# Sigmoid by tanh, and the rounding of the gated values moved to ScalarE, in a fused attention and expert kernel

## The chip, the cores and the metric

The kernel runs on one core of a Trainium2 chip, as one launch. The time is that of the device from start to end of the program, in microseconds (us). Of several runs the median is given.

## The reference

Four batches of 576 tokens, 8 heads of 64, so 2304 tokens of width 512. Three stages follow one another: attention with decay, a gated feed-forward layer, and a mixture of 8 experts whose weights P come from 8 rounds of Sinkhorn normalisation.

```python
scores = q @ k.T / 8 + decay ; attn = softmax(causal(scores)) ; x = attn @ v     # per head

g = x @ w_gate                       # 512 x 1536
silu = g * (1.0 / (1.0 + np.exp(-g)))
val = x @ w_val                      # 512 x 1536
x = silu * val @ w_out               # 1536 x 512

P = exp(x @ w_gate2 - max), rows and columns normalised in turn, 8 times
out = sum over e of P[:, e] * (relu(x @ w1[e]) @ w2[e])
```

All of it is float32.

## The kernel before, in words

Matrix products keep float32 accuracy by splitting each operand into a high part (the value rounded by a write to type fp32r) and a low part (value minus high part); a product is then three passes, high by high, high by low and low by high. So every value that goes into a product is first rounded by some engine (`..._hi`) and then subtracted (`..._lo`).

The program has a first stretch with the attention of batch 0 alone; three mixed batches, each with the gated layer of batch i beside the attention of batch i + 1; the gated layer of batch 3 alone (`tail`); and the steps of the experts, which take the rest.

The gated layer of a batch has 12 steps `s` (6 groups of weights by 2 halves of 288 tokens). Each step makes, for `f` = 0 and 1, a gate product G and a value product V of 128 x 288 (12 matmuls each) into PSUM, and then, one step later, four output products Y (6 matmuls each) that are added to x. The path of one block of values:

- ScalarE: sigmoid of G from PSUM to `sigmoid` (L884)
- VectorE: G times sigmoid to `gated_raw` (L1069, called "silu"), V times that, in place (L1074, "value")
- VectorE: cast of `gated_raw` to `gated_hi` (L1080), then `gated_lo` = `gated_raw` - `gated_hi` (L1083)
- TensorE: Y from both, and VectorE adds it to x (L1055, L1058)

In the attention of a head, TensorE computes scores S in four units, VectorE adds the decay and takes the negative maximum (L1002, `neg_max`), ScalarE takes exp (L795), VectorE normalises (L1020), TensorE transposes (T, L1363), ScalarE rounds the transposed (`probs_t_hi`, L803), VectorE subtracts (`probs_t_lo`, L1026), TensorE multiplies by v (P, L1385), ScalarE rounds the result (`xh`, L820) and VectorE subtracts (`xl`, L1039). A transposition waits for its normalised unit, for the `probs_t_lo` of the unit before, and, since it takes a bank of PSUM that P used, for `xl` of the head before. GpSimd computes the decay and the low parts of weights (`g_lo`, L703) and of v (`v_lo`, L746), and ScalarE their high parts (`g_hi`, L830, and `v_hi`, L814).

The order on every engine comes from one list of items (S, T, P, G, V, Y). `walk` goes over it, and at each position does the work of lag 0 for this item, of lag 1 for the item before it, and so on. What has which lag stands in `LAG` (a first number for batch 0's attention alone, a second for all others). `"sigmoid"` has lag 0, `"silu"` and `"value"` lag 1, `"gated_hi"` lag 2, `"gated_lo"` lag 3 in the part that matters here; `"turned_hi"` and `"x_hi"` have lag 0, `"exp"` 1, `"norm"` 2. Each engine works through its own queue in that order, and semaphores do the rest: `s_gp` and `s_vp` for the products, `s_sig`, `s_gs`, `s_hr`, `s_ghh` and `s_ghl` for the five steps of the path above.

```python
for p in range(len(items) + LAGS - 1):
    for lag in range(LAGS):
        if 0 <= p - lag < len(items):
            work(i, lag, *items[p - lag])
```

A table of ScalarE's functions is loaded by an instruction of its own (ACT_TABLE_LOAD) that the compiler puts ahead of a function that the present table lacks.

Of the kernel before, what the change touches and what calls it, by code (L numbers as in the profile page):

```python
# [21 lines left out]
F32 = mybir.dt.float32  # L22
F32R = mybir.dt.float32r
ALU = mybir.AluOpType
ACT = mybir.ActivationFunctionType
# [3 lines left out]
PARTS = 128  # L29
# [31 lines left out]
GC = SEQ // 2  # L61
GF = 2
# [106 lines left out]
def tail():  # L169
# [4 lines left out]
    for k, item in enumerate(gated[:-KT]):  # L174
# [10 lines left out]

LAG = {"exp": (1, 1), "turned_hi": (0, 0), "x_hi": (0, 0), "sigmoid": (0, 0), "qk_hi": (0, 2),
       "v_hi": (1, 1), "g_hi": (0, 1), "gated_hi": (2, 2), "bias": (0, 0),
       "turned_lo": (0, 1), "x_lo": (0, 1), "add": (0, 1), "norm": (2, 2), "k_lo": (3, 3),  # L190
       "silu": (1, 1), "value": (1, 1), "gated_lo": (2, 3), "decay": (1, 1),
# [20 lines left out]
def build(nc, qk, v_main, v_tail, forget, w_gated, w_route, w_expert, out):  # L212
    with ExitStack() as ctx:
        def at(name, offset, shape, dt):
            return nc.alloc_sbuf_tensor_at(name, shape, dt, offset=BASE + offset)

        def sem(name):
            return ctx.enter_context(nc.semaphore(name))
# [9 lines left out]
        o = O_W  # L228
# [17 lines left out]
        o = O_R + 8 * GW  # L246
        GHH = at("gated_hi", o, [PARTS, 2, GF, GC], F32R); o += 8 * GF * GC
# [28 lines left out]
        o = O_SLOT[1] + 4 * TPS * DM  # L276
# [3 lines left out]
        o = O_SLOT[0] + 60 * WP  # L280
# [11 lines left out]
        o = O_S  # L292
# [13 lines left out]
        CS = at("col_stat", o, [PARTS, 3, NE], F32); o += 12 * NE  # L306
        VRAW = at("v_raw", o, [PARTS, NT, HD], F32)
        LT = at("logit_cols", o, [PARTS, NTOK, 2 * NE], F32); o += 4 * NT * HD
        SIG = at("sigmoid", o, [PARTS, GF, GC], F32)
        HR = at("gated_raw", o + 4 * GF * GC, [PARTS, GF, GC], F32)  # L310
        assert BASE + o + 8 * GF * GC <= 229344

# [2 lines left out]
        def bank(b, n=512, off=0):  # L315
            return PS[:, 512 * b + off:512 * b + off + n]
# [8 lines left out]
        RING = 4  # L325
# [21 lines left out]
        s_gv = [sem("gate_value_loaded0"), sem("gate_value_loaded1")]  # L347
        s_go = [sem("gated_out_loaded0"), sem("gated_out_loaded1")]
        s_ghi = sem("g_hi_done"); s_glo = sem("g_lo_done");
        s_gp = sem("gate_product"); s_vp = sem("value_product"); s_sig = sem("sigmoid_done")  # L350
        s_gs = sem("silu_done"); s_hr = sem("gated_done"); s_ghh = sem("gated_hi_done")
        s_ghl = sem("gated_lo_done"); s_yp = sem("gated_out_product"); s_ya = sem("x2_piece_added")

# [32 lines left out]
        def steps(i, s, per, more):  # L386

            return per * GS * i + (per * s + more)
# [5 lines left out]
        def head_exists(i, j):  # L394
            return not (isinstance(i, int) and NH * (i + 1) + j >= HEADS)
# [14 lines left out]
        def behind(i, lag, name):  # L410

            return LAG[name][0 if first_batch(i) else 1] == lag

# [24 lines left out]
        def first_batch(i):  # L438
            return isinstance(i, int) and i < 0
# [342 lines left out]
        def _(act):  # L782
# [5 lines left out]
            def exps(i, j, u):  # L788

                par = j % 2  # L790
                act.wait_ge(s_bias, heads(i, j, NU, u + 1))
                for t in UNITS[u]:
                    r = ROWS[t]
                    p = PRB[0:r, POS[t]:POS[t] + KEYS[t]]
                    last = act.activation(p, p, ACT.Exp, bias=NEGMAX[0:r, par, t:t + 1], scale=-1.0,  # L795
                                          accum_out=PSUMS[0:r, par, t:t + 1])
                last.then_inc(s_exp, 1)

            def turned_hi(i, j, u):

                act.wait_ge(s_pt, heads(i, j, NU, u + 1))
                for dst, src in turned(i, u, PTH):
                    last = act.activation(dst, src, ACT.Copy)  # L803
                last.then_inc(s_pth, 1)

            def qk_hi(i, j):
                act.wait_ge(s_qk, heads(i, j, 32, 32))
                need(act, s_score, heads(i, j, NU, 0))
                act.activation(QKS[:, 0:2, :], QKRAW[:], ACT.Copy).then_inc(s_qkhi, 1)
# [6 lines left out]
            def x_hi(i, j, k):  # L816

                act.wait_ge(s_pv, heads(i, j, 2, k + 1))
                dst, src = x_place(i, j, k, XH)
                act.activation(dst, src, ACT.Copy).then_inc(s_xh, 1)  # L820
# [54 lines left out]
            def work(i, lag, kind, a, b):  # L875
                if kind == "S" and behind(i, lag, "exp"):
                    exps(i, a, b)
                if kind == "T" and behind(i, lag, "turned_hi"):
                    turned_hi(i, a, b)
                if kind == "P" and behind(i, lag, "x_hi"):  # L880
                    x_hi(i, a, b)
                if kind == "G" and behind(i, lag, "sigmoid"):
                    act.wait_ge(s_gp, steps(i, a, GF, b + 1))
                    act.activation(SIG[:, b, :], bank(RING + 2 * b, GC), ACT.Sigmoid).then_inc(s_sig, 1)  # L884

                if (kind, b) == ("S", 3) and head_exists(i, a + 1) and behind(i, lag, "qk_hi"):
                    qk_hi(i, a + 1)
                if (kind, b) == ("T", 0) and behind(i, lag, "v_hi"):
                    v_hi(i, a)
                piece = weight_piece(i, kind, a, b)  # L890
                if piece and behind(i, lag, "g_hi"):
                    g_hi(*piece)
                if lag == 0 and kind == "L" and b == 0:
                    logit_x_hi(a)
                if lag == 0 and kind == "L" and b == 3:
                    logit_copy(a)
                if lag == 0 and kind == "X":
                    x_hi_pieces(a, b)
                if lag == 0 and kind == "W" and b == 0:
                    w_hi(a, 0)  # L900
                if lag == 0 and kind == "W" and b == 1:
                    w_hi(a, 1)
                if lag == 0 and kind == "W" and b == 3:
                    u_hi(a)

            qk_hi(-1, 0)
            batches(act, work)


# [64 lines left out]
        def _(dve):  # L974
# [66 lines left out]
            def work(i, lag, kind, a, b):  # L1041
                if kind == "S" and behind(i, lag, "bias"):
                    bias(i, a, b)
                if kind == "T" and behind(i, lag, "turned_lo"):
                    turned_lo(i, a, b)
                if kind == "P" and behind(i, lag, "x_lo"):
                    x_lo(i, a, b)
                if kind == "Y" and behind(i, lag, "add"):

                    c = a % 2  # L1050
                    at = SEQ * i + GC * c
                    place, y = XR[:, b, at:at + GC], bank(RING + b, GC)
                    dve.wait_ge(s_yp, steps(i, a, KT, b + 1))
                    if a < 2:
                        dve.tensor_copy(place, y).then_inc(s_ya, 1)  # L1055
                    else:
                        dve.wait_ge(s_ya, steps(i, a - 1, KT, b + 1))
                        dve.tensor_tensor(place, y, place, ALU.add).then_inc(s_ya, 1)  # L1058

                if kind == "S" and behind(i, lag, "norm"):  # L1060
                    norm(i, a, b)
                if (kind, b) == ("S", 3) and head_exists(i, a + 1) and behind(i, lag, "k_lo"):
                    k_lo(i, a + 1)
                if kind == "G" and behind(i, lag, "silu"):

                    dve.wait_ge(s_sig, steps(i, a, GF, b + 1))
                    if a > 0:
                        dve.wait_ge(s_ghl, steps(i, a - 1, GF, b + 1))
                    dve.tensor_tensor(HR[:, b, :], bank(RING + 2 * b, GC), SIG[:, b, :], ALU.mult)\  # L1069
                        .then_inc(s_gs, 1)  # L1070
                if kind == "V" and behind(i, lag, "value"):
                    dve.wait_ge(s_gs, steps(i, a, GF, b + 1))
                    dve.wait_ge(s_vp, steps(i, a, GF, b + 1))
                    dve.tensor_tensor(HR[:, b, :], bank(RING + 1 + 2 * b, GC), HR[:, b, :], ALU.mult)\  # L1074
                        .then_inc(s_hr, 1)

                if kind == "V" and behind(i, lag, "gated_hi"):

                    dve.wait_ge(s_hr, steps(i, a, GF, b + 1))
                    dve.tensor_copy(GHH[:, a % 2, b, :], HR[:, b, :]).then_inc(s_ghh, 1)  # L1080
                if kind == "V" and behind(i, lag, "gated_lo"):
                    dve.wait_ge(s_ghh, steps(i, a, GF, b + 1))
                    dve.tensor_tensor(GHL[:, a % 2, b, :], HR[:, b, :], GHH[:, a % 2, b, :].bitcast(F32),  # L1083
                                      ALU.subtract).then_inc(s_ghl, 1)
                if lag == 0 and kind == "L" and b == 1:
                    logit_x_lo(a)
                if lag == 0 and kind == "L" and b == 4:
                    logits_out(a)
                if lag == 0 and kind == "X":
                    x_sums(a, b)  # L1090
                if lag == 0 and kind == "W" and b == 0:
                    w_sums(a)
# [506 lines left out]
```

## Time and profile before

| | |
|---|---|
| median of 3 runs | 2270.21 us (2269.8 to 2271.35) |
| the profiled execution | 2270.36 us, its span 2268.6 us |
| mean granted clock of TensorE | 0.988 of full speed |
| busy, TensorE matmuls | 2206.6 us, 12570 instructions |
| busy, VectorE | 1619.3 us, 3445 |
| busy, ScalarE | 1047.9 us, 1884 |
| busy, GpSimd | 1196.7 us, 977 |

In the rows, PE is TensorE (PEld its weight loads), DVE VectorE, ACT ScalarE, POOL GpSimd; L is a line of the kernel. A group has its line, engine, operation, output and inputs, shapes, the number of instructions, then busy us and mean ns of one, and then the time that the engine sat idle just before them and who ended that. Consecutive instructions of VectorE and ScalarE overlap by a little, so the distance between two starts tells more than one duration. Ends of matmuls are modelled.

### The profile page before, as it was taken

The numbers are of one execution on the slowest core, as the hardware profiler recorded it, in microseconds if no ns is written. First come the engines' busy times: TensorE is split into PE (matmuls) and PEld (weight loads), VectorE is DVE, ScalarE is ACT, GpSimd is POOL, SyncE is SP. The second block draws the span as 40 slices with busy tenths as digits, with TensorE's granted clock in tenths as the row PEclk, the third lists the DMA queues.
The fourth block names the chain that finished last, engine by engine and source line by source line (L and its number), as shares of the span: only waits on it lengthen the run. The fifth ranks groups of instructions, "written<-read, shape, count | busy, mean of one in ns | idle before, by whom it ended". The sixth has DMA issues, their size and how long they took to land.

```text
span 2268.6 us, 34798 instructions
## 1 busy us (share of the span) xinstructions
PE 2206.6 (97%) x12570; PEld 2023.5 (89%) x12570; DVE 1619.3 (71%) x3445; ACT 1047.9 (46%) x1884; POOL 1196.7 (53%) x977
## 2 busy tenths in 40 slices
PE   5799999999999999999999999999999999999999
PEld 4699999999999888888889889898898888988988
DVE  6879889889877677766677666666677666666665
ACT  5667767767733334333343333333443333333332
POOL 6656656656447335454455554544556545445443
PEclk8799999999999999999999999999999999999999
DMA  5333333333231021212212222122122321221221
GB/s 143 92 96 109 111 97 109 112 96 109 75 100 57 29 72 59 75 56 75 72 59 75 91 68 75 56 75 73 58 75 64 95 75 56 75 74 58 75 65 66
DMA packets 142011, 178.58 MB, mean 79 GB/s; under 512 B 10448, under 2 KB 112848, under 8 KB 138768
## 3 DMA queue, kind: packets, MB, share of 16 engines
q1 hardware_dynamic: 141840, 176.36, 25.7%
q8 instruction: 100, 1.64, 0.3%
q14 instruction: 71, 0.58, 0.1%
HBM read 171.53 MB, written 4.79 MB: 78 GB/s over the span
## 4 chain that ended last, share of the span: by engine, by line
PE 83%; DVE 7%; ACT 3%; issue 3%; DMA 2%; POOL 1%; SPq 0%; DVEq 0%; POOLq 0%; ACTq 0%
PE psum L1317 50%; PE psum L1457 30%; PE psum L1385 2%; DMA qk_raw<-qk 1%; PE psum L1363 1%; DVE gated_hi L1080 1%; DVE gated_lo L1083 1%; ACT probs L795 1%; DVE probs_t_lo L1026 1%; DVE probs L1002 1%; DVE qk_split L1033 1%; DVE probs L1020 1%; POOL decay L682 1%; ACT L795 1%; ACT L884 1%
## 5 line engine op out<-in xcount | busy, mean ns | idle before, releaser
L711 POOL TENSOR_TENSOR w_pieces_lo<-w_pieces,w_pieces_hi 128x768 fp32r<-128x768 f32 x192 | 406.5, 2139 | 731.7 <-DVE w_pieces L1129 731.7
L1250 DVE SCALAR_TENSOR_TENSOR acc<-psum,route_p,acc 128x512 f32<-128x512 f32 x516 | 385.6, 748 | 235.5 <-PE psum L1317 235.2
L1317 PE MATMUL psum<-u_hi,hidden_lo 128*128 128x512 f32 x1152 | 457.4, 397 | 0.0
L1317 PE MATMUL psum<-u_lo,hidden_hi 128*128 128x512 f32 x1152 | 455.0, 395 | 0.0
L1457 PE MATMUL psum<-x_pieces_hi,w_pieces_hi 128*128 128x384 f32 x1344 | 449.5, 334 | 0.0
L1457 PE MATMUL psum<-x_pieces_hi,w_pieces_lo 128*128 128x384 f32 x1344 | 449.1, 334 | 0.0
L1317 PE MATMUL psum<-u_hi,hidden_hi 128*128 128x512 f32 x1152 | 448.0, 389 | 0.0
L913 ACT ACTIVATE hidden_hi<-z 128x384 fp32r<-128x384 f32 x288 | 148.9, 524 | 417.7 <-DVE z L1219 208.0
L839 ACT ACTIVATE w_pieces_hi<-w_pieces 128x768 fp32r<-128x768 f32 x192 | 183.4, 955 | 253.3 <-DMA w_pieces<-w_expert 207.0
L1457 PEld LDWEIGHTS psum<-x_pieces_hi,w_pieces_hi 128*128 128x128 f32 x1344 | 252.5, 188 | 23.9
L1457 PE MATMUL psum<-x_sums_lo,w_pieces_hi 128*128 128x384 f32 x768 | 258.2, 336 | 0.0
L1317 PEld LDWEIGHTS psum<-u_hi,hidden_lo 128*128 128x128 f32 x1152 | 215.8, 187 | 45.8
L1457 PEld LDWEIGHTS psum<-x_pieces_hi,w_pieces_lo 128*128 128x128 f32 x1344 | 252.3, 188 | 0.0
L703 POOL TENSOR_TENSOR g_lo<-g_raw,g_hi 128x512 fp32r<-128x512 f32 x144 | 195.8, 1370 | 101.8 <-ACT g_hi L830 101.4
L1317 PEld LDWEIGHTS psum<-u_hi,hidden_hi 128*128 128x128 f32 x1152 | 216.4, 188 | 27.9 <-DVE hidden_lo L1224 0.4
L1317 PEld LDWEIGHTS psum<-u_lo,hidden_hi 128*128 128x128 f32 x1152 | 215.9, 187 | 27.3
L716 POOL TENSOR_TENSOR u_lo<-u_raw,u_hi 128x1024 fp32r<-128x1024 f32 x96 | 231.6, 2412 | 15.9 <-ACT u_hi L843 15.9
L1317 PE MATMUL psum<-xh,g_hi 128*128 128x288 f32 x768 | 232.3, 303 | 6.5 <-DVE x L1058 3.3
L1317 PE MATMUL psum<-xh,g_lo 128*128 128x288 f32 x768 | 226.9, 295 | 0.0
L1317 PE MATMUL psum<-xl,g_hi 128*128 128x288 f32 x768 | 226.8, 295 | 0.0
L1457 PE MATMUL psum<-x_lo,w_pieces_hi 128*128 128x384 f32 x576 | 194.1, 337 | 0.0
L1224 DVE SCALAR_TENSOR_TENSOR hidden_lo<-z,hidden_hi 128x384 fp32r<-128x384 f32 x288 | 171.5, 595 | 18.9 <-ACT hidden_hi L913 18.7
(134 smaller groups left out, 4250.6 us busy)
## 6 DMA issues: line engine op xcount, KB each, us to landing
w_pieces<-w_expert SPq DMA_DIRECT2D x192, 256.0 KB, 3.2
u_raw<-w_expert SPq DMA_DIRECT2D x96, 512.0 KB, 4.7
g_raw<-w_gated SPq DMA_DIRECT2D x24, 1024.0 KB, 5.0
qk_raw<-qk SPq DMA_DIRECT2D x64, 288.0 KB, 4.4
g_raw<-w_gated SPq DMA_DIRECT2D x24, 512.0 KB, 3.7
neg_cum_rows<-neg_cum SPq DMA_DIRECT2D x32, 288.0 KB, 4.6
out<-acc SPq DMA_DIRECT2D x18, 256.0 KB, 3.4
v_raw<-v_main SPq DMA_DIRECT2D x32, 128.0 KB, 2.1
```

The lines of the kernel that those rows point to most:

```text
L682: last = pool.tensor_scalar(DEC[0:r, POS[t]:POS[t] + KEYS[t]], NCB[par][0:r, 0:KEYS[t]], CQH[0:r, par, t:t + 1], INV_SCALE, ALU.add, ALU.mult)
L703: pool.tensor_tensor(GLO[g % 2][:, w], GRAW[g % 2][:, w], GHI[g % 2][:, w].bitcast(F32), ALU.subtract).then_inc(s_glo, 1)
L711: pool.tensor_tensor(WL[n % 2][:, a:b, :], WR[n % 2][:, a:b, :], WH[n % 2][:, a - A22:b - A22, :].bitcast(F32), ALU.subtract).then_inc(s_w ...
L716: pool.tensor_tensor(UL[n % 2][:], UR[n % 2][:], UH[n % 2][:].bitcast(F32), ALU.subtract)\
L795: last = act.activation(p, p, ACT.Exp, bias=NEGMAX[0:r, par, t:t + 1], scale=-1.0, accum_out=PSUMS[0:r, par, t:t + 1])
L839: act.activation(WH[n % 2][:, a - A22:b - A22, :], WR[n % 2][:, a:b, :], ACT.Copy).then_inc(s_wh, 1)
L913: act.activation(hidden(HH, n, f, th), z, ACT.Relu).then_inc(s_hh, 1)
L1224: dve.scalar_tensor_tensor(out=hidden(HL, n, f, th), in0=z, scalar=0.0, in1=hidden(HH, n, f, th).bitcast(F32), op0=ALU.max, op1=ALU.subtract)\
L1250: dve.scalar_tensor_tensor(out=acc, in0=y, scalar=p, in1=acc, op0=ALU.mult, op1=ALU.add)\
L1317: last = pe.matmul(out_ap, a, b, start=start and i == 0, stop=stop and i == len(passes) - 1)
L1385: last = pe.matmul(PS[:, at + q - q0:at + q1 - q0], v, p, start=x == 0, stop=x == len(passes) - 1, skip_group_check=True)
L1457: last = pe.matmul(bank(a, TH), u, v, start=m < 4 and i == 0, stop=i == len(passes) - 1, skip_group_check=True)
```

## The change

Sigmoid(g) is written as (1 + tanh(g/2)) / 2. ScalarE computes tanh with an input scale of 0.5. VectorE's first product becomes (tanh + 1) times G, its second (V times 0.5) times that; both are scalar_tensor_tensor in place of tensor_tensor. The rounding of `gated_raw` to `gated_hi` leaves VectorE and becomes a Copy on ScalarE, at the same lag of 2, with the same semaphores: it waits for the value product and releases `gated_lo`.

```diff
-LAG = {"exp": (1, 1), "turned_hi": (0, 0), "x_hi": (0, 0), "sigmoid": (0, 0), "qk_hi": (0, 2),
+LAG = {"exp": (1, 1), "turned_hi": (0, 0), "x_hi": (0, 0), "tanh": (0, 0), "qk_hi": (0, 2),
...
-                if kind == "G" and behind(i, lag, "sigmoid"):
+                if kind == "G" and behind(i, lag, "tanh"):
                     act.wait_ge(s_gp, steps(i, a, GF, b + 1))
-                    act.activation(SIG[:, b, :], bank(RING + 2 * b, GC), ACT.Sigmoid).then_inc(s_sig, 1)
+                    act.activation(SIG[:, b, :], bank(RING + 2 * b, GC), ACT.Tanh, scale=0.5).then_inc(s_sig, 1)
+
+                if kind == "V" and behind(i, lag, "gated_hi"):
+                    act.wait_ge(s_hr, steps(i, a, GF, b + 1))
+                    act.activation(GHH[:, a % 2, b, :], HR[:, b, :], ACT.Copy).then_inc(s_ghh, 1)
...
                     if a > 0:
                         dve.wait_ge(s_ghl, steps(i, a - 1, GF, b + 1))
-                    dve.tensor_tensor(HR[:, b, :], bank(RING + 2 * b, GC), SIG[:, b, :], ALU.mult)\
-                        .then_inc(s_gs, 1)
+                    dve.scalar_tensor_tensor(out=HR[:, b, :], in0=SIG[:, b, :], scalar=1.0, in1=bank(RING + 2 * b, GC),
+                                             op0=ALU.add, op1=ALU.mult).then_inc(s_gs, 1)
...
-                    dve.tensor_tensor(HR[:, b, :], bank(RING + 1 + 2 * b, GC), HR[:, b, :], ALU.mult)\
-                        .then_inc(s_hr, 1)
-
-                if kind == "V" and behind(i, lag, "gated_hi"):
-
-                    dve.wait_ge(s_hr, steps(i, a, GF, b + 1))
-                    dve.tensor_copy(GHH[:, a % 2, b, :], HR[:, b, :]).then_inc(s_ghh, 1)
+                    dve.scalar_tensor_tensor(out=HR[:, b, :], in0=bank(RING + 1 + 2 * b, GC), scalar=0.5,
+                                             in1=HR[:, b, :], op0=ALU.mult, op1=ALU.mult).then_inc(s_hr, 1)
+
```

How the order moves is shown at one place of the first mixed batch, around the second half of the first head's product with v (its result is `xh` and `xl` of 64x320). On VectorE, before:

```order
L1069 TENSOR_TENSOR gated_raw<-psum,sigmoid 128x288
L1080 CAST gated_hi<-gated_raw 128x288
L1074 TENSOR_TENSOR gated_raw<-psum,gated_raw 128x288
L1083 TENSOR_TENSOR gated_lo<-gated_raw,gated_hi 128x288
L1026 TENSOR_TENSOR probs_t_lo<-psum,probs_t_hi 128x128
L1026 TENSOR_TENSOR probs_t_lo<-psum,probs_t_hi 128x2x128
L1080 CAST gated_hi<-gated_raw 128x288
L1039 TENSOR_TENSOR xl_54<-psum,xh_52 64x320
L1083 TENSOR_TENSOR gated_lo<-gated_raw,gated_hi 128x288
L1002 ISA probs,neg_max<-psum,decay 64x576
```

and of the change, at the same place:

```order
L1073 SCALAR_TENSOR_TENSOR gated_raw<-tanh_half,psum 128x288
L1078 SCALAR_TENSOR_TENSOR gated_raw<-psum,gated_raw 128x288
L1083 TENSOR_TENSOR gated_lo<-gated_raw,gated_hi 128x288
L1030 TENSOR_TENSOR probs_t_lo<-psum,probs_t_hi 128x128
L1030 TENSOR_TENSOR probs_t_lo<-psum,probs_t_hi 128x2x128
L1043 TENSOR_TENSOR xl_54<-psum,xh_52 64x320
L1083 TENSOR_TENSOR gated_lo<-gated_raw,gated_hi 128x288
L1006 ISA probs,neg_max<-psum,decay 64x576
```

Both casts have left VectorE's queue, one of them from directly ahead of `xl`. On ScalarE, before:

```order
L884 ACT_TABLE_LOAD
L884 ACTIVATE sigmoid<-psum 128x288
L803 ACTIVATE probs_t_hi<-psum 128x128
L803 ACTIVATE probs_t_hi<-psum 128x2x128
L830 ACTIVATE g_hi_66<-g_raw_64 128x512
L820 ACTIVATE xh_52<-psum 64x320
L814 ACTIVATE v_hi<-v_raw 128x5x64
L795 ACT_TABLE_LOAD
L795 ACTIVATE probs,prob_sum<-probs,neg_max 64x576
L803 ACTIVATE probs_t_hi<-psum 128x3x128
```

and of the change:

```order
L884 ACTIVATE tanh_half<-psum 128x288
L888 ACTIVATE gated_hi<-gated_raw 128x288
L803 ACTIVATE probs_t_hi<-psum 128x128
L803 ACTIVATE probs_t_hi<-psum 128x2x128
L830 ACTIVATE g_hi_66<-g_raw_64 128x512
L820 ACTIVATE xh_52<-psum 64x320
L814 ACTIVATE v_hi<-v_raw 128x5x64
L888 ACTIVATE gated_hi<-gated_raw 128x288
L795 ACTIVATE probs,prob_sum<-probs,neg_max 64x576
L803 ACTIVATE probs_t_hi<-psum 128x3x128
```

The two table loads are gone, and the two copies stand ahead of `probs_t_hi` and of exp. Over the whole program ScalarE has 98 table loads before and 2 of the change; the instructions of TensorE, GpSimd and the DMA queues are the same in the same order.

## Rows read from the trace of the kernel before

**Rows 1.** The page, part 1: busy us, share of the span, instructions, by engine.

```profile
PE 2206.6 (97%) x12570; PEld 2023.5 (89%) x12570; DVE 1619.3 (71%) x3445; ACT 1047.9 (46%) x1884; POOL 1196.7 (53%) x977
```

**Rows 2.** Windows: PE, PEld, DVE, ACT, POOL busy (instructions), clock, DMA share, GB/s.

```profile
117.00:287.00 170.00, 165.72 (x1241) 161.75 (x1241) 146.96 (x399) 128.82 (x255) 107.30 (x141) 0.99 0.36 106
...
627.00:750.00 123.00, 118.98 (x873) 114.39 (x873) 91.31 (x159) 42.44 (x74) 67.56 (x42) 1.00 0.20 65
```

**Rows 3.** Waits of weight loads and matmuls, 117 to 750: us, times, longest.

```profile
PEld psum L1363 <- issue: 13.5, 32, 1.3
PEld psum L1317 <- POOL g_lo L703: 4.5, 4, 1.2
PEld psum L1317 <- DVE x L1058: 3.2, 3, 2.0
PEld psum L1317 <- DVE neg_max L1002: 2.0, 3, 0.7
PEld psum L1317 <- DVE gated_lo L1083: 1.1, 3, 0.4
PEld psum L1317 <- DVE gated_raw L1074: 0.9, 1, 0.9
...
PE psum L1363 <- DVE xl L1039: 5.1, 6, 1.1
...
PE psum L1363 <- DVE probs_t_lo L1026: 2.7, 3, 0.9
```

**Rows 4.** Groups of instructions by line, whole span.

```profile
L1080 DVE CAST gated_hi<-gated_raw 128x288 fp32r<-128x288 f32 x96 | 62.3, 649 | 0.7
L1083 DVE TENSOR_TENSOR gated_lo<-gated_raw,gated_hi 128x288 fp32r<-128x288 f32 x96 | 76.1, 793 | 0.7
L795 ACT ACT_TABLE_LOAD x48 | 61.6, 1283 | 0.8
L814 ACT ACTIVATE v_hi<-v_raw 128x320 fp32r<-128x320 f32 x32 | 14.9, 466 | 0.1
L1224 DVE SCALAR_TENSOR_TENSOR hidden_lo<-psum,hidden_hi 128x384 fp32r<-128x384 f32 x96 | 53.5, 557 | 81.4 <-ACT hidden_hi L913 81.4
L1215 DVE TENSOR_TENSOR z<-psum,u 128x384 f32<-128x384 f32 x96 | 53.4, 557 | 27.0 <-PE psum L1457 27.0
L1250 DVE SCALAR_TENSOR_TENSOR acc<-psum,route_p,acc 128x512 f32<-128x512 f32 x516 | 385.6, 748 | 235.5 <-PE psum L1317 235.2
L1243 DVE TENSOR_TENSOR acc<-psum,acc 128x512 f32<-128x512 f32 x18 | 12.2, 684 | 3.8 <-PE psum L1317 3.8
```

**Rows 5.** Timeline, VectorE and weight loads near 149: start, us, instruction.

```profile
148.02 0.87 DVE L1080 CAST gated_hi<-gated_raw 128x288 fp32r<-128x288 f32 x1
148.81 0.47 DVE L1039 TENSOR_TENSOR xl<-psum,xh 64x320 fp32r<-64x320 f32 x1
...
149.51 0.31 PEld L1363 LDWEIGHTS psum<-ident,probs 128*128 128x128 f32 x3 [0.82 <-issue]
```

**Rows 6.** Timeline, VectorE, GpSimd and weight loads near 267.

```profile
265.66 1.02 DVE L1080 CAST gated_hi<-gated_raw 128x288 fp32r<-128x288 f32 x1
...
266.97 0.99 DVE L1083 TENSOR_TENSOR gated_lo<-gated_raw,gated_hi 128x288 fp32r<-128x288 f32 x1
...
268.41 0.47 DVE L1039 TENSOR_TENSOR xl<-psum,xh 64x320 fp32r<-64x320 f32 x1
...
265.14 1.37 POOL L703 TENSOR_TENSOR g_lo<-g_raw,g_hi 128x512 fp32r<-128x512 f32 x1
...
269.11 0.31 PEld L1363 LDWEIGHTS psum<-ident,probs 128*128 128x128 f32 x3 [1.29 <-issue]
```

**Rows 7.** Timeline, VectorE and weight loads near 720.

```profile
717.43 1.22 DVE L1080 CAST gated_hi<-gated_raw 128x288 fp32r<-128x288 f32 x1
718.69 1.98 DVE L1083 TENSOR_TENSOR gated_lo<-gated_raw,gated_hi 128x288 fp32r<-128x288 f32 x1
...
721.09 0.19 PEld L1317 LDWEIGHTS psum<-xh,g_hi 128*128 128x128 f32 x1 [0.84 <-DVE x L1058]
```

More of the change, by code:

```diff
@@ L308, in build @@
         LT = at("logit_cols", o, [PARTS, NTOK, 2 * NE], F32); o += 4 * NT * HD
-        SIG = at("sigmoid", o, [PARTS, GF, GC], F32)
+        SIG = at("tanh_half", o, [PARTS, GF, GC], F32)
         HR = at("gated_raw", o + 4 * GF * GC, [PARTS, GF, GC], F32)
@@ L349, in build @@
         s_ghi = sem("g_hi_done"); s_glo = sem("g_lo_done");
-        s_gp = sem("gate_product"); s_vp = sem("value_product"); s_sig = sem("sigmoid_done")
+        s_gp = sem("gate_product"); s_vp = sem("value_product"); s_sig = sem("tanh_done")
         s_gs = sem("silu_done"); s_hr = sem("gated_done"); s_ghh = sem("gated_hi_done")
```

## The prediction

> **What bounds the kernel now.** I read the busy shares first [rows 1]: TensorE has an instruction in flight for 2206.6 of 2268.6 us, the other engines for 1619.3 us or less. So time falls only where TensorE stands still. The change touches the stretch with gated work, about 117 to 750 us, so that stretch is read by windows [rows 2]: in one of the three batches that run gated work beside attention (170 us long, three alike) TensorE is busy 165.72 of 170 us, VectorE 146.96, ScalarE 128.82; in the last batch, gated work alone, TensorE is busy 118.98 of 123 us. The granted clock is at its full level (0.99 and 1.00). Matmuls overlap, which hides short stops, so stops are counted at the weight loads [rows 3]: 25.2 us in the rows shown and about 2 in smaller ones. That is the ceiling: a change to ScalarE and VectorE that leaves TensorE's instructions as they are can take these 27 us at most (1.2% of the time).
>
> The waits come in a pattern, once in each of the three mixed batches: a transposition that waits for `xl`, 0.82 us [rows 5], another, 1.29 us [rows 6], a third that waits for `probs_t_lo`, 0.9 us, 1.2 us on GpSimd's `g_lo`, 0.67 us on `neg_max` (2.0 over 3) and 0.37 us on `gated_lo` (1.1 over 3) [rows 3]. Transpositions stand under "issue" there, since a semaphore instruction sits between their waits and them; the matmul view, whose two rows close the group, names `xl` and `probs_t_lo`. The rest falls in the last batch: 3.2 us behind additions to x (L1058), 0.9 us behind a value product (L1074), and 0.9 us of the `g_lo` row (4.5 less three times 1.2), just before which an addition ends as well. Together 5.0 us.
>
> **The change, part by part.** *VectorE loses 96 casts*, 62.3 us of its time [rows 4], 24 per batch. *ScalarE gains 96 copies* of 128x288 from SBUF. The nearest row is `v_hi`, 128x320 in 466 ns [rows 4]; that is the upper bound, scaling it by columns gives the lower one, 0.42, and I take 0.44: 42 us in all, between 40 and 45. *ScalarE loses 96 table loads* of 1283 ns: 61.6 us ahead of exp [rows 4] and as many ahead of the sigmoid, 123 us; the listing of the changed program has 2 loads where there were 98. In the three mixed batches, where all these loads stand, ScalarE's balance is 72 x 0.44 less 123, so -91 us, a quarter of its work there. In the last batch it gains 24 x 0.44 = 10.6 us with the engine busy 42.44 of 123 us [rows 2]. None of the three is a term by itself: TensorE's matmuls cover them. Where that cover is gone, a copy costs its 0.44 us and a cast saves its 0.65.
>
> *192 tensor_tensor become scalar_tensor_tensor* on VectorE. The nearest rows are at 128x384 with one operand in PSUM: 557 ns against 557 ns for tensor_tensor [rows 4]. I take zero, as it is the same pair of operands. The upper bound is 748 against 684 ns at 128x512, where the scalar is a column in memory [rows 4]: 0.064 x 192 = 12 us of VectorE's time, far under the 62 us that it loses. A gain is excluded, since not even the wider form is faster.
>
> *The waits.* The rounding now crosses engines twice: VectorE's product, ScalarE's copy, VectorE's `gated_lo`. ScalarE's new wait is for the value product; queued behind it are exp, `turned_hi` and `x_hi`, for which VectorE waits and in the end TensorE. The product has lag 1, the copy lag 2, `gated_lo` lag 3: each hop has one item of the walk, about 1 us (170 us for some 176 items), and a copy takes 0.44.
>
> What each stop loses, from the rows:
> - The first before `xl` [rows 5]: a cast starts at 148.02 and `xl` at 148.81. Without it `xl` comes 0.79 us earlier, and TensorE stood for 0.82. Gain 0.8.
> - The second [rows 6]: a cast starts at 265.66; `gated_lo` follows at 266.97, 0.99 us long, with an addition of 0.37 between. Without the cast `gated_lo` is reached at 266.03, waits until GpSimd's `g_lo` ends at 266.51, and is through by about 266.8 where it was 267.9. `xl` comes 1.1 us earlier. Gain 1.1 of 1.29.
> - `gated_lo` (0.37): two instructions ahead of it stands a stretched cast, which the change removes. Gain 0.35.
> - `neg_max` (0.67): VectorE is late by a cast and by a `gated_lo` held up beside GpSimd; without the table load `g_hi` and then `g_lo` come earlier, which may free it. Bounds 0 and 0.67; I take 0.4.
> - `probs_t_lo` (0.9): its chain starts at a bias that moves forward together with TensorE. `g_lo` (1.2): GpSimd works through its own queue for 9 us ahead of it. Gain 0 for both; bounds 0 and all of it.
>
> That is 2.65 per batch, 8.0 us in three. In the last batch an addition of L1058 stands behind a cast of 1.22 us and a `gated_lo` of 1.98 us [rows 7]. Without the cast all of it starts over 1 us earlier and the stop of 0.84 us goes. The other stops there have a stretched cast ahead as well; of the longest, 2.0 us, half stays, behind a long subtraction for the logits. So 4.0 of 5.0. Sum 12.0 us. Against it stand 1.2 us for stops that earlier arrivals uncover, as `probs_t_lo` and `g_lo` are late next. What is saved passes to the end, since the rest of the program is one queue of matmuls. So -10.8 us against the profiled execution's own 2270.36 us, 0.15 above the median of the runs: about **2259.5 us**.
>
> **Two rules weighed.** A cast averages 649 ns and `gated_lo` 793 [rows 4], but in rows 5 to 7 casts last 0.87, 1.02 and 1.22, and the one of rows 6 ends 0.17 us after GpSimd's `g_lo`. The Trainium skill (SBUF — State Buffer, Who interferes with whom) has an exclusive lock here: a 2-port VectorE instruction, or one with two SBUF inputs, cannot run beside a GpSimd instruction that reads SBUF. By it ScalarE's copies are free of such waits but `gated_lo` is not, which is the first rival below. The Trainium skill also keeps simple arithmetic on VectorE (ScalarE: Activation LUTs, Rules for kernel authors), which speaks against the copies; by that rule they would be the dearer form, but the casts' measured mean here is 649 ns, above the 0.44 us of a copy.
>
> **The rivals.**
> 1. *The hold-up changes its carrier.* `gated_lo` is reached earlier, meets the same GpSimd instruction, and all behind it starts when it did. For it: in rows 6 both were held. Against it: in rows 5 nothing stands between cast and `xl`. Then 0.8 x 3 and half of the last batch, 2.4, remain: -4.8, less 1.4 of uncovered stops: **2267 us**.
> 2. *Nearly all stops go*, as ScalarE without table loads also hurries exp and `g_hi`, and through them `probs_t_lo` and `g_lo`: 20 of 27 us, **2250 us**. Against it: those two are late behind VectorE's and GpSimd's own queues [rows 3].
> 3. *Slower: ScalarE stops for the value product.* Its wait for VectorE, 86% busy in a mixed batch, now stands ahead of `turned_hi`. From the point where a product ends later than ScalarE is through with its lag 1, wait and copy delay `turned_hi`, `probs_t_lo` and the next transposition. Price: a copy of 0.44 and a wait of 0.4 in each of 24 heads, 20 us, less the 10.8: **2280 us**. Against it: VectorE has less work than before.
> 4. *The tables are loaded all the same*, if Tanh and Exp had none in common. The listing with its 2 loads excludes it.
>
> **How the numbers follow.** Chances: forecast 0.62, rival 1 0.22, rival 2 0.09, rival 3 0.07. A change within 0.2% (4.5 us) is about what a measurement of this kernel can tell from none. By its bounds (nothing from `neg_max` and half of the last batch; or all of both, of `g_lo` and of `probs_t_lo`) the forecast reaches from 2252 to 2263. Rival 1 extends that to 2268, and half of rival 2 lies above 2252. Faster: forecast, rival 2 and a quarter of rival 1, 0.77. Same: the rest of rival 1 and a little of rival 3, 0.18. Slower 0.05.
>
> **What would show it.** ScalarE's busy time should fall by about 81 us to 967, VectorE's by about 62 to 1557 [rows 1], less what `gated_lo` takes over. The matmuls' waits for `xl` should fall from 5.1 us to under 1, the weight loads' for L1058 from 3.2 to about 1, while those for `probs_t_lo` and `g_lo` stay. TensorE's instructions keep their durations. The forecast is wrong if `gated_lo`'s mean rises from 793 ns towards 1 us with the stops unchanged (rival 1), if ScalarE's copy waits long for L1078, the value product's new line (rival 3), or if the scalar_tensor_tensor lasts longer than the tensor_tensor did.

## The result and the profile after

The changed kernel takes **2248.91 us** (median of 5 runs, 2247.04 to 2252.11) against 2270.21 us of the kernel before, a ratio of 0.9906 [0.9894, 0.9917]. That is faster, by twice the amount that was forecast, and below the low end of the range (2252). A later repetition gave 0.9913 [0.9898, 0.9928]. The profiled execution took 2250.32 us with a span of 2248.5 us, 20.1 us less than before.

The page, part 1, answering to [rows 1]:

```profile
PE 2201.7 (98%) x12570; PEld 2023.3 (90%) x12570; DVE 1561.9 (69%) x3349; ACT 961.5 (43%) x1884; POOL 1203.9 (54%) x977
```

VectorE and ScalarE did what was foreseen: 1561.9 us (1557 expected) and 961.5 us (967 expected). The windows of the first mixed batch and of the last one, for [rows 2] (about the same pieces of work, in windows now 5 and 3 us shorter):

```profile
117.00:282.00 165.00, 164.40 (x1247) 161.59 (x1246) 133.50 (x378) 96.34 (x246) 108.88 (x142) 1.00 0.38 109
612.00:732.00 120.00, 118.68 (x878) 115.25 (x877) 78.78 (x136) 51.78 (x98) 68.81 (x42) 1.00 0.20 66
```

In 170 us TensorE had 4.3 us with nothing in flight; in 165 us it has 0.6. The waits from 117 to 732 us, for [rows 3]:

```profile
PEld psum L1363 <- issue: 5.9, 24, 0.8
PEld psum L1317 <- DVE gated_raw L1078: 1.6, 1, 1.6
PEld psum L1497 <- issue: 0.7, 4, 0.2
...
PE psum L1363 <- DVE probs_t_lo L1030: 1.8, 3, 0.6
PE psum L1317 <- DVE gated_raw L1078: 1.3, 1, 1.3
```

Of the rows of before, those for `g_lo`, for the additions to x, for `neg_max`, for `gated_lo` and for `xl` are gone. `probs_t_lo` remains, smaller. The stop for a value product in the last batch has grown from 0.91 to 1.56 us; it stands ahead of the same weight load in both programs, before:

```profile
727.63 0.19 PEld L1317 LDWEIGHTS psum<-gated_hi,g_hi 128*128 128x128 f32 x1 [0.91 <-DVE gated_raw L1074]
```

and in the changed kernel:

```profile
708.64 0.19 PEld L1317 LDWEIGHTS psum<-gated_hi,g_hi 128*128 128x128 f32 x1 [1.56 <-DVE gated_raw L1078]
```

The groups, for [rows 4]:

```profile
L1083 DVE TENSOR_TENSOR gated_lo<-gated_raw,gated_hi 128x288 fp32r<-128x288 f32 x96 | 71.2, 742 | 3.3 <-ACT gated_hi L888 3.1
L1078 DVE SCALAR_TENSOR_TENSOR gated_raw<-psum,gated_raw 128x288 f32<-128x288 f32 x96 | 43.5, 453 | 24.4 <-PE psum L1317 23.7
L1073 DVE SCALAR_TENSOR_TENSOR gated_raw<-tanh_half,psum 128x288 f32<-128x288 f32 x96 | 43.0, 448 | 29.3 <-ACT tanh_half L884 28.9
L888 ACT ACTIVATE gated_hi<-gated_raw 128x288 fp32r<-128x288 f32 x96 | 41.9, 436 | 18.4 <-DVE gated_raw L1078 18.0
```

A copy takes 436 ns (0.44 was taken). `gated_lo` did not take over the hold-up of the casts: its mean fell from 793 to 742 ns.

**Where the 20.1 us went.** Both programs run the same matmuls in the same order, so the lead of the changed kernel can be read at the same weight load in both, and what it grows by across a stop is what that stop gave. The starts are from the timelines of the two traces, the first mixed batch in full:

| weight load, after | before | changed | lead |
|---|---|---|---|
| T, start of the batch | 118.17 | 117.56 | 0.61 |
| T, after a stretch at reduced clock | 122.98 | 121.94 | 1.04 |
| T, after the stop for `gated_lo` | 144.21 | 142.81 | 1.40 |
| T, after the first `xl` | 151.36 | 149.15 | 2.21 |
| T, after `probs_t_lo` | 152.96 | 150.45 | 2.51 |
| T, ahead of the stop that names `g_lo` | 166.58 | 163.91 | 2.67 |
| G, after it | 169.44 | 165.56 | 3.88 |
| T, ahead of `neg_max` | 233.21 | 229.34 | 3.87 |
| T, after `neg_max` | 241.70 | 236.95 | 4.75 |
| T, after the second `xl` | 272.57 | 266.55 | 6.02 |
| T, end of the second mixed batch | 443.06 | 432.02 | 11.04 |
| T, end of the third | 612.97 | 596.81 | 16.16 |
| first matmul of the experts | 750.42 | 730.28 | 20.14 |
| last group of them | 2255.11 | 2235.05 | 20.06 |

So 1.0 us comes before the gated work has done anything, 5.0, 5.0 and 5.1 us from the mixed batches, 4.0 from the last one, and the experts' stage passes it on all but unchanged. Of the 1.0 us, 0.4 arises where the granted clock rises from its lower level (1.2 GHz) to its upper one (2.4 GHz), which it does a little sooner in the changed kernel: its mean is 0.76 from 117 to 123 us before and 0.86 from 117 to 122 us there.

### The profile page after: what moved, and what is told of

Same layout as the page of the kernel before. It is cut to its first block, busy times and chain, and to the rows that moved or that the text cites. A ratio compares the mean times of both kernels' runs of the same rounds, so it can differ in the third digit from the quotient of the medians.

```text
span 2248.5 us, 34702 instructions
## 1 busy us (share of the span) xinstructions
PE 2201.7 (98%) x12570; PEld 2023.3 (90%) x12570; DVE 1561.9 (69%) x3349; ACT 961.5 (43%) x1884; POOL 1203.9 (54%) x977
## 4 chain that ended last, share of the span: by engine, by line
PE 93%; DVE 2%; DMA 2%; ACT 1%; issue 1%; POOL 0%; SPq 0%; POOLq 0%; DVEq 0%; ACTq 0%
PE psum L1317 58%; PE psum L1457 31%; PE psum L1385 3%; PE psum L1363 2%; DMA qk_raw<-qk 1%; DVE probs L1024 0%; DMA w_pieces<-w_expert 0%; DVE probs_t_lo L1030 0%; ACT qk_split L809 0%; POOL decay L682 0%; ACT probs L795 0%; DVE qk_split L1037 0%; DVE xl L1043 0%; DVE probs L1006 0%; DMA neg_cum_rows<-neg_cum 0%
```

## The experiments

Two theories at the outset. **V**: the gain is VectorE's, which loses the casts ahead of what TensorE waits for. **T**: it is ScalarE's, whose 96 table loads delayed exp and `g_hi` and all that follows from them. Later the question was what in a cast costs: its time on VectorE, or that it is held up beside GpSimd. Where something spare is added, its result is not read. Beside the time stands the **stretch** from the first to the last `gated_lo` of the profiled execution (624.1 us before, 605.8 in the changed kernel, 605.7 in its repetition), since it leaves out the first 120 us: the first weight load of the first mixed batch starts anywhere from 116.0 to 120.0 us in these traces. Each stretch is that of one execution, and the two of the changed kernel are the only measure of its noise.

### One half of the change at a time

Copies on ScalarE, Sigmoid and tensor_tensor kept:

```diff
+                if kind == "V" and behind(i, lag, "gated_hi"):
+                    act.wait_ge(s_hr, steps(i, a, GF, b + 1))
+                    act.activation(GHH[:, a % 2, b, :], HR[:, b, :], ACT.Copy).then_inc(s_ghh, 1)
...
-                    dve.tensor_copy(GHH[:, a % 2, b, :], HR[:, b, :]).then_inc(s_ghh, 1)
```

> Half of the change alone: the rounding of the gated values on ScalarE, sigmoid and its 96 table loads kept. Theory V (the gain is the casts that no longer stand in VectorE's queue ahead of additions to x, xl and neg_max): nearly all of the 21 us, so 2248 to 2254 us, the stop before 169.5 us gone. Theory T (the gain needs the table loads gone, which hurries exp and g_hi, and through them GpSimd's g_lo): at most a third, 2263 to 2270 us, with the stop of 1.2 us per batch still there. Rival 3 of the prediction (ScalarE, now with copies and loads, delays turned_hi): over 2270 us.

Measured: 2251.86 us, 0.9917 [0.9904, 0.9931], stretch 608.3. All 96 table loads stand there, 1283 ns each, and the time is that of the full change within what can be told. Theory T is refuted for this half. The stretch is 2.5 us longer than in the changed kernel, and a stop of 0.4 us is left in each mixed batch, so what tanh adds to the copies is at most about that.

Tanh and the two scalar_tensor_tensor, the cast left on VectorE:

```diff
-   act.activation(SIG[:, b, :], bank(RING + 2 * b, GC), ACT.Sigmoid).then_inc(s_sig, 1)
+   act.activation(SIG[:, b, :], bank(RING + 2 * b, GC), ACT.Tanh, scale=0.5).then_inc(s_sig, 1)
...
+   dve.scalar_tensor_tensor(out=HR[:, b, :], in0=SIG[:, b, :], scalar=1.0, in1=bank(RING + 2 * b, GC),
+                            op0=ALU.add, op1=ALU.mult).then_inc(s_gs, 1)
```

> The other half alone: tanh on ScalarE, two table loads in all, scalar_tensor_tensor on VectorE, casts left on VectorE. Theory V: little, 2264 to 2270 us, with both stops before xl and the one at the additions still there. Theory T: most of it, 2250 to 2256 us. If the two halves add up, their gains sum to 21 us; if they are needed together, the sum is clearly less.

Measured: 2261.49 us, 0.9957 [0.9944, 0.9969], stretch 615.9: 9.6 us faster with every cast in place, which is more than V allowed and less than T asked for. The timelines near 144 and 262 us show why. The cast that was 0.87 us long at 148.02 [rows 5], and that of 1.02 us at 265.66 [rows 6], are now through before or as GpSimd's `g_lo` begins:

```profile
144.78 0.30 DVE L1080 CAST gated_hi<-gated_raw 128x288 fp32r<-128x288 f32 x1
144.81 1.41 POOL L703 TENSOR_TENSOR g_lo<-g_raw,g_hi 128x512 fp32r<-128x512 f32 x1 [1.94 <-ACT g_hi L830]
...
261.82 0.29 DVE L1080 CAST gated_hi<-gated_raw 128x288 fp32r<-128x288 f32 x1
```

and in the waits both stops for `xl` are gone, while others stand as they did in [rows 3]:

```profile
PEld psum L1317 <- POOL g_lo L703: 4.5, 4, 1.2
PEld psum L1317 <- DVE x L1058: 3.2, 3, 2.1
PEld psum L1317 <- DVE neg_max L1002: 1.5, 3, 0.5
```

The halves give 19.2 and 9.6 us, together 21.3: they largely remove the same stops, one by taking the cast away, the other by moving it off GpSimd's instruction. In the last batch no table loads stand, and the tanh form left its stops as they were.

### Is it VectorE's time or the hold-up?

A spare cast of the same value, in the changed kernel, at the place of the old one:

```diff
+                if kind == "V" and behind(i, lag, "gated_hi"):
+                    dve.wait_ge(s_hr, steps(i, a, GF, b + 1))
+                    dve.tensor_copy(SPARE[:, b, :], HR[:, b, :])
```

> The changed kernel, and in addition VectorE casts the same values at the old place into a spare tile that nobody reads (24 more casts per batch, no new wait for anyone). Theory V: VectorE's time ahead of what TensorE waits for is back, so the time returns to that of tanh_only, 2262 to 2270 us. Theory T: it stays at 2249 to 2253 us.

Measured: 2259.81 us, 0.9951 [0.9939, 0.9964], stretch 613.8. A cast whose result nobody reads takes back about half of the gain (less than V had asked for), so a good part of it was the cast's place in VectorE's queue, not the chain of data. With it comes back a row that the changed kernel had lost, three stops of 1.2 us that name `g_lo`, one in each mixed batch and at the same weight load as before:

```profile
PEld psum L1321 <- POOL g_lo L704: 3.7, 3, 1.2
```

In the kernel before, the cast replaced by a second run of the value product that writes rounded, so the instruction count stays:

```diff
+   dve.tensor_tensor(GHH[:, a % 2, b, :], bank(RING + 1 + 2 * b, GC), HR[:, b, :], ALU.mult)\
+       .then_inc(s_ghh, 1)
    dve.tensor_tensor(HR[:, b, :], bank(RING + 1 + 2 * b, GC), HR[:, b, :], ALU.mult)\
        .then_inc(s_hr, 1)
...
-   dve.tensor_copy(GHH[:, a % 2, b, :], HR[:, b, :]).then_inc(s_ghh, 1)
```

> The kernel before, but VectorE writes the rounded value straight from PSUM (value product times silu, into gated_hi) next to the unrounded one, so no cast from SBUF; both stay on VectorE, at lag 1. If the stretch of the cast by GpSimd is what cost (mean 649 ns, 0.30 at its shortest), each instruction takes about 0.45 unstretched and the time falls by 5 to 12 us, 2258 to 2265 us. If it is only the count of instructions ahead, it stays within 4 us of before, 2266 to 2274 us.

Measured: 2253.74 us, 0.9923 [0.991, 0.9935], stretch 609.7: 17.3 us faster than before, below both ranges expected, with the rounding still on VectorE and ScalarE's program untouched. The group of the new instruction shows the difference, 453 ns where the cast had 649:

```profile
L1074 DVE TENSOR_TENSOR gated_hi<-psum,gated_raw 128x288 fp32r<-128x288 f32 x96 | 43.5, 453 | 19.2 <-PE psum L1315 18.0
```

The edit also moves the rounding one item of the walk forward, to lag 1. This run alone doesn't part the missing hold-up from the new place; the spare instructions below do so in part.

The same with Tanh (both edits above in one kernel):

```diff
+   dve.scalar_tensor_tensor(out=GHH[:, a % 2, b, :], in0=bank(RING + 1 + 2 * b, GC), scalar=0.5,
+                            in1=HR[:, b, :], op0=ALU.mult, op1=ALU.mult).then_inc(s_ghh, 1)
```

> Tanh as in the change, but the rounded values are written by VectorE straight from PSUM (round_from_psum with tanh), nothing moved to ScalarE. If what counts is only that no cast from SBUF stands beside GpSimd, and table loads add what they added between copies_only and the change (3 us), 2248 to 2251 us. If VectorE's sheer time counts, the change stays ahead by the 43 us that this one keeps on VectorE: 2252 to 2258 us.

Measured: 2253.91 us, 0.9927 [0.9914, 0.9939], stretch 608.4, the same time as without Tanh. Once no stretched cast is there, the table loads cost nothing that the time shows, and 1.3 us of the stretch.

The changed kernel with that extra product, unread, then with a sum over the same SBUF value at the old cast's place, then with the spare cast moved up to the value product:

```diff
+   dve.tensor_tensor(SPARE[:, b, :], bank(RING + 1 + 2 * b, GC), HR[:, b, :], ALU.mult)
```

> The changed kernel, plus one instruction more on VectorE per block (0.45 us, one operand in PSUM, result to a spare tile that nobody reads) ahead of the value product. Unlike the spare casts it cannot be held up beside GpSimd if the lock is what stretches. If the hold-ups are the price of a cast: 2249 to 2253 us. If VectorE's time is: 43 us come back, as with the spare casts, so 2258 to 2263 us.

```diff
+                if kind == "V" and behind(i, lag, "gated_hi"):
+                    dve.wait_ge(s_hr, steps(i, a, GF, b + 1))
+                    dve.tensor_reduce(SPARE[:, b:b + 1], HR[:, b, :], AX.X, ALU.add)
```

> The changed kernel, plus a sum over the 288 elements of each block (tensor_reduce, one operand in SBUF, one element out), at the place of the old cast. About 0.35 to 0.4 us each, longer than a cast alone (0.30), but if the hold-up is a lock that a cast takes and this does not, it is never stretched. Lock theory: its mean equals its shortest, and the time is 2249 to 2254 us. Place theory (an instruction at lag 2 costs, whatever it is): 2258 to 2262 us, as with the spare casts.

```diff
+   dve.tensor_copy(SPARE[:, b, :], HR[:, b, :])
```

> The changed kernel, plus a spare cast from SBUF at the place where after_spare_psum had its instruction, directly ahead of the value product. Lock theory: the casts are stretched here too and cost more than the unstretched ones of 0.45 us, 2255 to 2262 us. Place theory: 2250 to 2254 us, as with after_spare_psum.

| spare instruction, 96 of them | ns: shortest / median / longest | total us | time us | ratio | stretch |
|---|---|---|---|---|---|
| none (repeated) | | | 2251.42 | 0.9913 [0.9898, 0.9928] | 605.7 |
| product from PSUM, lag 1 | 437 / 457 / 459 | 43.5 | 2251.99 | 0.9923 [0.9909, 0.9937] | 609.0 |
| cast, lag 1 | 290 / 311 / 2978 | 62.1 | 2255.76 | 0.9933 [0.9921, 0.9946] | 610.3 |
| sum over a row, lag 2 | 431 / 444 / 456 | 42.6 | 2253.71 | 0.9924 [0.9911, 0.9938] | 609.9 |
| cast, lag 2 | 291 / 310 / 1958 | 54.1 | 2259.81 | 0.9951 [0.9939, 0.9964] | 613.8 |

The instances of one instruction, by its output's name, of the last and of the fourth row:

```profile
L1084 DVE CAST spare<-gated_raw x96: 291/310/1958, 124.6 to 738.2; 128x288 fp32r<-128x288 f32 x96
```

```profile
L1084 DVE TENSOR_REDUCE spare<-gated_raw x96: 431/444/456, 126.2 to 735.6; 128x1 f32<-128x288 f32 x96
```

A cast is the shortest of the three when nothing stands against it, and the dearest in the kernel. At lag 2 it adds 8.0 us to the stretch and the sum, at the same place, 4.1. At lag 1 the pair (4.53 and 3.29) cannot be told apart. So both theories of its price have a share: 40 us more of work on VectorE costs 3 to 4 us here, and the hold-up about as much again at the cast's old place. The intervals of the two at lag 2 end and begin beside each other (0.9938 and 0.9939); it is the stretch that parts them, and the stop that names `g_lo`: 1.2 us in each mixed batch with the cast, 0.36 us ahead of the same weight load with the sum.

That the casts are stretched by GpSimd can be read off one by one. Of the 96 casts of the kernel before, 49 last over 0.46 us, and each of these ends 0.16 to 0.17 us after an instruction of GpSimd has ended; so do all 41 such casts among the 96 spare ones at lag 2. Of the 96 sums, 36 begin and end while one GpSimd instruction runs, 27 of them inside a `g_lo`, and none is stretched.

### The copy one item earlier

```diff
-       "v_hi": (1, 1), "g_hi": (0, 1), "gated_hi": (2, 2), "bias": (0, 0),
+       "v_hi": (1, 1), "g_hi": (0, 1), "gated_hi": (1, 1), "bias": (0, 0),
```

> The changed kernel with the copy at lag 1 in place of 2, so ScalarE reaches it one item earlier and waits for the value product there. The prediction's third rival: the wait then delays turned_hi and exp, and the time goes up by 3 to 20 us, 2252 to 2269 us. If ScalarE's room covers it: 2247 to 2251 us.

Measured: 2262.76 us, 0.9965 [0.9952, 0.9978], stretch 618.9. ScalarE now waits for the value product, and everything behind the copy waits with it. The waits of ScalarE, in the changed kernel and then here:

```profile
ACT gated_hi L888 <- DVE gated_raw L1078: 18.0, 17, 3.3
```

```profile
ACT gated_hi L888 <- DVE gated_raw L1078: 79.1, 60, 6.1
```

In each mixed batch TensorE now stops 0.6 us for a transposition, 1.1 us where `g_lo` had been named, and 0.5 us each for `qk_split` and an addition to x. This is the third rival of the prediction, made real by one item of lag: 11 to 14 us of the 21 go back.

### The stop that grew

The stop of 1.6 us, at 708.64, is for a value product that stands on VectorE behind four sums for the experts' weights (L1124 to L1129, 0.8 to 2.1 us each, from 702.57). The same four stood there before (0.4 to 1.8 us each, from 722.05), when the stop was 0.91 us. Their place was moved, first four items earlier, then one item later:

```diff
-W_ITEMS = {4: (0, 0), 6: (0, 1), 8: (0, 2), 70: (1, 0), 72: (1, 1), 74: (1, 2), 78: (0, 3)}
+W_ITEMS = {4: (0, 0), 6: (0, 1), 8: (0, 2), 66: (1, 0), 72: (1, 1), 74: (1, 2), 78: (0, 3)}
```

> The changed kernel with VectorE's four sums of expert weights for the second step four items earlier in the last batch. They stand ahead of the value product for which TensorE waits 1.5 us there. If that stop goes: 1 to 1.5 us less than the changed kernel; if the sums collide with the additions there instead, 0 to 2 us more.

Measured: 2256.75 us, 0.9936 [0.9924, 0.9949], stretch 612.4, so worse, and by more than the 2 us allowed for. Its timeline near 702 us:

```profile
699.94 2.05 DVE L1124 TENSOR_TENSOR w_pieces<-w_pieces 128x256 f32<-128x256 f32 x1
701.92 1.48 DVE L1125 TENSOR_TENSOR w_pieces<-w_pieces 128x256 f32<-128x256 f32 x1
703.32 2.02 DVE L1127 TENSOR_TENSOR w_pieces<-w_pieces 128x256 f32<-128x256 f32 x1
705.37 1.37 DVE L1129 TENSOR_TENSOR w_pieces<-w_pieces 128x256 f32<-128x256 f32 x1
706.66 1.18 DVE L1062 TENSOR_TENSOR x<-psum,x 128x288 f32<-128x288 f32 x3
...
707.16 0.29 PEld L1317 LDWEIGHTS psum<-xh,g_hi 128*128 128x128 f32 x1 [5.80 <-DVE x L1062]
```

Four sums with both inputs in SBUF, 1.4 to 2.1 us each, stand ahead of the additions that TensorE needs, and it stops for 5.8 us.

```diff
-W_ITEMS = {4: (0, 0), 6: (0, 1), 8: (0, 2), 70: (1, 0), 72: (1, 1), 74: (1, 2), 78: (0, 3)}
+W_ITEMS = {4: (0, 0), 6: (0, 1), 8: (0, 2), 71: (1, 0), 72: (1, 1), 74: (1, 2), 78: (0, 3)}
```

> The changed kernel with the four sums of expert weights one item later in the last batch, behind the value product for which TensorE waits 1.5 us. If the sums only have to be out of the way of that product: 1 to 1.5 us less than the control. If they then stand ahead of an addition to x that is due, as when they stood earlier: up to 6 us more.

> The changed kernel once more, as a control beside the next run: 2247 to 2251 us.

Measured together: 2250.09 us (0.9906 [0.9889, 0.9922]) one item later, 2251.42 us (0.9913 [0.9898, 0.9928]) for the changed kernel without an edit. The stop shrank from 1.6 to 1.1 us (now for a gate product, L1073, behind the same sums), and the times cannot be told apart. No variant beats the changed kernel.

## Why the prediction was right in sign and wrong in size

Point by point, per mixed batch, from the table of leads:

| step | forecast gain | measured |
|---|---|---|
| first stop for `xl` | 0.8 | 0.8 (1.40 to 2.21) |
| second stop for `xl` | 1.1 | 1.3 (4.75 to 6.02) |
| `gated_lo` | 0.35 | 0.36 (1.04 to 1.40) |
| `neg_max` | 0.4 | 0.9 (3.87 to 4.75) |
| `probs_t_lo` | 0 | 0.3 (2.21 to 2.51) |
| `g_lo` | 0 | 1.2 (2.67 to 3.88) |
| sum | 2.65 | 5.0 |
| last batch, whole | 4.0 | 4.0 (16.16 to 20.14) |
| stops uncovered, whole | -1.2 | none in the mixed batches; -0.65 in the last one, within its 4.0 |

What held: the bound, the ceiling of 27 us (the stops over 0.25 us make 22 of them, and 4 of these are left; the many short ones, which the prediction counted in, stayed), the price of a copy (0.44) and of the scalar_tensor_tensor (448 and 453 ns against 453 for the tensor_tensor, in the kernel with copies alone), both stops for `xl`, and `gated_lo`.

The last batch came out right in its sum by luck. Its longest stop, 2.05 us, of which half was to stay, went whole, as did those of 0.46, 0.84, 0.79 and 0.33 us; the stop for the value product, whose 0.9 us had been counted as gained, grew by 0.65. These errors cancel.

**The step that failed** is the sentence "`g_lo` (1.2): GpSimd works through its own queue for 9 us ahead of it. Gain 0". It took the name in the wait row for the cause. The timeline of the kernel before, around that stop:

```profile
164.36 1.30 POOL L703 TENSOR_TENSOR g_lo<-g_raw,g_hi 128x512 fp32r<-128x512 f32 x1
165.23 0.60 DVE L1080 CAST gated_hi<-gated_raw 128x288 fp32r<-128x288 f32 x1
...
166.94 1.06 POOL L746 TENSOR_TENSOR v_lo<-v_raw,v_hi 128x320 fp32r<-128x320 f32 x1
167.17 1.14 DVE L1083 TENSOR_TENSOR gated_lo<-gated_raw,gated_hi 128x288 fp32r<-128x288 f32 x1
...
167.96 1.48 POOL L703 TENSOR_TENSOR g_lo<-g_raw,g_hi 128x512 fp32r<-128x512 f32 x1
168.88 1.18 DVE L1058 TENSOR_TENSOR x<-psum,x 128x288 f32<-128x288 f32 x3
...
169.44 0.19 PEld L1317 LDWEIGHTS psum<-xh,g_hi 128*128 128x128 f32 x1 [1.23 <-POOL g_lo L703]
```

and the same place of the changed kernel:

```profile
163.56 0.45 DVE L1083 TENSOR_TENSOR gated_lo<-gated_raw,gated_hi 128x288 fp32r<-128x288 f32 x1
164.59 1.18 DVE L1062 TENSOR_TENSOR x<-psum,x 128x288 f32<-128x288 f32 x3
165.82 1.29 POOL L703 TENSOR_TENSOR g_lo<-g_raw,g_hi 128x512 fp32r<-128x512 f32 x1
...
165.56 0.19 PEld L1317 LDWEIGHTS psum<-xh,g_hi 128*128 128x128 f32 x1
```

In the changed kernel the weight load at 165.56 starts before that same `g_lo` (the one of 167.96 before) even begins, so it cannot need it. Before, `g_lo` ended at 169.44, in the very moment in which the load started; it was merely the instruction that ended last. The load needs an addition to x, which frees its place in PSUM (the kernel waits for `s_ya` ahead of it): the first of three began 0.56 us before the load there and 0.97 us before it here, where nothing had to wait. In the kernel with the earlier sums, whose row of 5.80 us names the addition itself, the distance is 0.50. The additions were late behind a cast of 0.60 us, held up beside a `g_lo` that ended at 165.66, and a `gated_lo` of 1.14 us, held up beside `v_lo`. That was the pattern that the prediction had seen in the last batch [rows 7], whose stop of 0.84 us it priced rightly: an addition stands behind a cast and a `gated_lo`. It even noted that an addition ends just before the `g_lo` row, for the one stop of that row in the last batch, and did not look at the three in the mixed ones. The experiments confirm it: without the casts the row is gone (a stop of 0.4 us at most is left in its place), with Tanh alone it stands at "4.5, 4, 1.2" as before, and a spare cast in the changed kernel, whose result no instruction reads, brings its three stops of 1.2 us back. This one step is 3.6 us of the 9.3 by which the sum (10.8) fell short of 20.1. `neg_max` is 1.4 more (taken at 0.4 between bounds of 0 and 0.67, its stop gave 0.71, and a transposition 2.7 us behind it another 0.18), `probs_t_lo` 0.9, the second `xl` 0.5, the lead between rows of the table that belongs to no stop (2.51 to 2.67) 0.5, the deduction 1.2, and the start 1.0.

**Uncovered stops.** No new one over 0.25 us came. The one for a value product in the last batch grew by 0.65 us, behind the stretched sums, which the prediction had not looked at. In the mixed batches neither of those named as late next grew: the stop ahead of `probs_t_lo`'s transposition went from 1.1 to 0.8 us, and that of `g_lo` went whole.

**The rivals.** *The hold-up changes its carrier*: refuted as a whole, `gated_lo`'s mean fell (it is held up still: 742 ns in the mean, 439 at the shortest, 1997 at the longest). *Nearly all stops go, 2250*: that is the time that came, but not by the way it named. Its cause was ScalarE without table loads; the kernel with copies alone keeps all loads and has 0.9917 against 0.9906 and 0.9913 with overlapping intervals. The stops went because VectorE's queue lost its stretched casts. *Slower by ScalarE's wait*: not at lag 2 (18.0 us in all, in 17 waits); at lag 1 it is real. The chance of rival 2, 0.09, was too low: the ceiling had been counted, and most of it went.

**The two rules.** The casts' lengths, 291 ns at the shortest and 1958 at the longest beside a constant 431 to 456 for the sum and 437 to 459 for the product from PSUM, fit the exclusive lock, and so do the ends of the stretched casts, 0.16 to 0.17 us behind GpSimd's. The Trainium skill (SBUF — State Buffer, Who interferes with whom) says that a cast can enter a 2-port mode and contend, that `tensor_reduce` on trn2 never does, and that an instruction with at most one SBUF input outside those modes doesn't: this case's traces agree in all three. The Trainium skill (ScalarE: Activation LUTs, Rules for kernel authors) puts `relu`, `max`, `min`, `add` and `mul` on VectorE and not on ScalarE; the prediction took that for a copy as well. Here moving the cast was worth 19 us: 0.44 us on an engine that is 43% busy against 0.65 on one that TensorE waits for. But the rounding could also stay on VectorE, as a product from PSUM, for all but 2 to 5 us of that gain.

**What stays open.** Why the first 117 us differ between two programs whose instructions there are almost the same: the lead there was 0.6 us here, and the mean granted clock of that stretch 0.78 before and 0.83 and 0.78 in the two profiled executions of the changed kernel. No run has the cast itself at lag 1 in the kernel before, which would part place and hold-up there. Whether the 1.6 us stop can be had is open too.

## What to carry to other kernels

A wait row names who ended last, not who was needed: before a stop is priced at nothing, look at the timeline in front of it for what else ended there and, above all, whether a stretched instruction stands in that queue. Where VectorE and GpSimd work side by side, price a cast or a two-input SBUF instruction by its mean in the trace and not by its shortest form; moving it to ScalarE, or writing the rounded value straight from a PSUM operand, both took it out here (-19 and -17 us). A copy placed on another engine wants one item more of lag than the value it waits for: one item less cost 11 to 14 us here.

## What the hardware showed that was not expected

After the stop of 5.8 us in the kernel with the earlier sums, TensorE came back at half clock. Windows of it (columns as in [rows 2]):

```profile
702.00:708.00 6.00, 0.84 (x3) 0.84 (x4) 5.97 (x7) 0.05 (x1) 4.46 (x3) 0.81 0.15 60
708.00:713.00 5.00, 5.00 (x25) 5.00 (x24) 0.66 (x2) 0.00 (x0) 0.00 (x0) 0.55 0.00 0
713.00:720.00 7.00, 7.00 (x55) 7.00 (x54) 4.32 (x9) 4.16 (x9) 5.44 (x4) 1.00 0.00 0
```

From 708 to 713 the granted clock was 0.55 (nearly all of it at 1.2 GHz, the lower of its two levels, and not 2.4), with weight loads 0.24 us apart instead of 0.13, and back at 1.00 in the next window. So the stop of 5.8 us cost some 2.4 us more than its own length (an estimate: 22 loads at 0.24 us, from 707.2 to 712.5, in place of 0.13). That accounts for the run's longer stretch: 5.8 and 2.4 us more, less the 1.6 us of the stop that went, are the 6.6 between 605.8 and 612.4. In the kernel before, whose longest stop in the last batch was 2.05 us, the clock stayed at 1.00 there [rows 2].

A table load of ScalarE took 1283 ns. In the kernel before one began at 144.43, 0.02 us behind the end of the instruction ahead of it, and the sigmoid at 145.72, right behind the load, so a switch cost 1.3 us there. The Trainium skill (ScalarE: Activation LUTs, What ACT_TABLE_LOAD costs) gives the same 1283 ns for the load and a drain of about 1380 ns beside it, 2.66 us for a switch. No gap of that size stands ahead of the load or behind it in this trace, so here the 1.3 us hold.
